# Turning activations by 32x32 blocks and transfers, and a new order of the opening, in a recurrence with two MLP blocks

## The edit

Block 1: the turn from dim to token order is made by VectorE transposes of 32x32 blocks into a buffer, and 16 transfers per unit put the blocks in their places in x; x's columns stand in a new order, which the weights' rows and columns follow on the host. Block 2: each chunk of x is block-transposed by VectorE, and 16 transfers per unit fill x_t, from which the MLP's input is split. The last residual writes the columns back in the output's order in three instructions. The opening's loads, stages and the plan of the first unit stand in another order; keys and queries have a semaphore each; identity and causal mask are one load; 12 more warm-up matmuls stand after the first keys.

```diff
+SQ = 32
+BLOCKS = P // SQ
+LINE = KD * SQ
+TURNED = 16 * BLOCKS * BLOCKS
...
-    out = [("gate", 0), ("load", 0), ("gate", 1)] + pre(0) + [("scale", 0), ("gate", 2), ("score", 0), ("keys", 0)]
-    out += pre(1) + [("column", 0), ("mask", 0)] + pre(2) + [("part", 0), ("part", 1), ("part", 2), ("score", 1), ("sums", 0)]
...
+    out = [("gate", 0), ("gate", 1)] + pre(0) + [("gate", 2), ("score", 0), ("keys", 0), ("unread", 12)]
+    out += pre(1) + [("mask", 0)] + pre(2) + [("scale", 0), ("score", 1), ("sums", 0), ("keys", 1), ("column", 0)]
...
-TURN_AT = [(2, 4, 6), (1, 1, 3)] + [(0, 1, 2)] * (NU - 3) + [(-4, -3, -2)]
+TURN_FIRST_AT = (1, 2, 3)
...
-    for s, what, g in ((1, "high", 2), (2, "weight", 3), (4, "high", 4), (5, "weight", 5)):
+    for s, what, g in ((0, "scale", 2), (1, "high", 2), (1, "column", 2), (2, "high", 3), (3, "low", 3),
+                       (5, "high", 4), (6, "high", 5), (7, "low", 5)):
...
+    for k, s in enumerate(TURN_FIRST_AT):
+        then.setdefault(s, []).append(("turn", k))
     for u in range(NU):
...
+        then.setdefault(u * NF + (2 if u else 8), []).append(("stats", u))
...
-            then[made[u * PAIRS + k + 1]].append(("act", u * KD + k))
+            then[made[u * PAIRS + k + 1]] += [("act", u * KD + k), ("turn", u * KD + k)]
...
-STATS_AT, INPUT_AT, INPUT2_AT = 5, 7, 6
+STATS_AT, INPUT_AT, INPUT2_AT = 5, 7, 7
+
+TURN2_AT, TURN2_FIRST_AT = (0, 1, 2), (8, 9, 10)
...
                 if u:
-                    sy.wait_ge(s_turn, HC * u)
+                    sy.wait_ge(s_turn, KD * u)
...
+            def turn_rows(u):
+                b, c, chunks = UNITS[u]
+                sy.wait_ge(s_turn, KD * (u + 1))
+                for i in range(BLOCKS):
+                    for j in range(BLOCKS):
+                        src = blocks[i * SQ:(i + 1) * SQ, j, :, :, :].rearrange("p c k r -> p c (k r)")
+                        dst = x[j * SQ:(j + 1) * SQ, b, c:c + chunks, i * LINE:(i + 1) * LINE]
+                        engine.dma_start(dst, src).then_inc(s_x, 16)
+
+
+            def feed(r, n):
+                sy.wait_ge(s_turn2, n_turned(r, n))
...
+                for j in range(BLOCKS):
+                    for i in range(BLOCKS):
+                        engine.dma_start(lines2[i * SQ:(i + 1) * SQ, j, :, :, :],
+                                         blocks2[j * SQ:(j + 1) * SQ, i, :, :, :]).then_inc(s_x2, 16)
...
                 if m % PAIRS == 1:
                     fill_gaps(m // PAIRS - 1)
+                if m % PAIRS == 0 and m >= 2 * PAIRS:
+                    turn_rows(m // PAIRS - 2)
+            turn_rows(NU - 2)
             fill_gaps(NU - 1)
             token_weights(0)
+            turn_rows(NU - 1)
...
-                    if what == "turn":
-                        b, c0, _ = UNITS[m // HC]
-                        c, src = c0 + m % HC, hid_banks[BANK_AT[0][what, m]][:, 0:DIM].rearrange("p (k s r) -> p k s r", k=KD, s=2)
-                        ac.wait_ge(s_turn, m + 1)
...
+            def turn(m):
+                u, k = divmod(m, KD)
...
+                src = x_t[:, k, :].rearrange("p (c j t) -> p c j t", c=HC, t=SQ)
+                dst = blocks[:, :, :, k, :].rearrange("p j c r -> p c j r")
+                engine.transpose(dst, src).then_inc(s_turn)
+
+
+            def turn2(r, n, j):
+                b, c, _ = ALL[n]
...
+                src = x[:, b, c + j, :].rearrange("p (i k r) -> p i k r", i=BLOCKS, k=KD)
+                engine.transpose(blocks2[:, :, :, j, :], src).then_inc(s_turn2)
...
-                        engine.tensor_tensor(dst, acc[j][:, 0:DIM], x[:, b, c, :], ALU.add).then_inc(s_res)
+                        for to, at, src in zip(in_pairs(dst), in_pairs(acc[j][:, 0:DIM]), in_lines(x[:, b, c, :])):
+                            last = engine.tensor_tensor(to, at, src, ALU.add)
+                        last.then_inc(s_res)
...
-                    if what == "turn":
-                        te.wait_ge(s_const, 32)
-                        te.wait_ge(s_y_t, 2 * PAIRS * (m // HC + 1))
-                        te.wait_ge(s_gap, 96 * (m // HC + 1))
-                        bank_free(0, (what, m))
-                        cols = slice(m % HC * CH, (m % HC + 1) * CH)
-                        for k in range(KD):
-                            t = engine.transpose(hid_banks[BANK_AT[0][what, m]][:, k * P:(k + 1) * P], x_t[:, k, cols],
-                                                 ident[:, :])
-                        t.then_inc(s_turn)
...
-                        if n + 1 < NT and 0 <= f - INPUT2_AT < KD:
-                            block_input(r, n + 1, f - INPUT2_AT)
```

More of the change, by code:

```diff
@@ L108 @@
 LAST_SUMS_AT, LAST_OUTPUT_AT = 9, 10
-TURN_AT = [(2, 4, 6), (1, 1, 3)] + [(0, 1, 2)] * (NU - 3) + [(-4, -3, -2)]
-PARTS = {("decay", 5): 7, ("keyed", 5): 8}
+TURN_FIRST_AT = (1, 2, 3)
+PARTS = {("decay", 5): 6, ("invert", 5): 7, ("keyed", 5): 8}
 def stage_plan():
-    first, then = {0: [("invert", PAIRS)], 1: [("keyed", PAIRS), ("part", 6)]}, {}
+    first, then, after = {0: [("invert", PAIRS)], 1: [("keyed", PAIRS)]}, {}, {}
     for m in range(PAIRS + 1, ITEMS):
@@ L124, in stage_plan @@
         for what, at in zip(("decay", "invert", "keyed"), steps):
-            first.setdefault(at, []).append((what, m))
+            to = after if what == "invert" and PAIRS + 1 < m < 2 * PAIRS else first
+            to.setdefault(at, []).append((what, m))
             if (what, m) in PARTS:
-                first[at].append(("part", PARTS[what, m]))
+                to[at].append(("part", PARTS[what, m]))
     for m, s in enumerate(GROUPS_AT, PAIRS):
@@ L132, in stage_plan @@
     then[LAST_OUTPUT_AT] = [("product", m - 1)] + then.get(LAST_OUTPUT_AT, [])
-    for s, what, g in ((1, "high", 2), (2, "weight", 3), (4, "high", 4), (5, "weight", 5)):
+    for s, what, g in ((0, "scale", 2), (1, "high", 2), (1, "column", 2), (2, "high", 3), (3, "low", 3),
+                       (5, "high", 4), (6, "high", 5), (7, "low", 5)):
         then.setdefault(s, []).append((what, g))
-    for s, g in ((2, 2), (5, 4)):
+    for s, at in after.items():
+        then[s] = at + then.get(s, [])
+    for s, g in ((2, 2), (6, 4)):
         first[s].append(("low", g))
+    for k, s in enumerate(TURN_FIRST_AT):
+        then.setdefault(s, []).append(("turn", k))
     for u in range(NU):
[L138 to L141, removed]
+        then.setdefault(u * NF + (2 if u else 8), []).append(("stats", u))
     made = {m: s for s, at in then.items() for what, m in at if what == "product"}
@@ L186, in mix_plan @@
     plan[last + 1].append(("weight", 2 * KD + 1))
+    for j, f in enumerate(TURN2_FIRST_AT):
+        plan.setdefault(last + f, []).append(("turn", NU, j))
     b, g = B - 1, 2 * KD + 2
@@ L225, in bank_uses @@
             for what in () if r else PLAN.get(n * NF + f, ()):
-                if what[0] == "turn":
-                    use(what, two())
                 if what[0] == "sums" and what[1] + 1 < LATE or what[0] == "product" and what[1] + 2 >= LATE:
@@ L274, in build_program @@
         g_sb = sb("g_sb", [P, KD])
-        ident = sb("ident", [P, P])
+        consts = sb("consts", [P, P + CH])
+        ident, mask = consts[:, 0:P], consts[:, P:P + CH]
         mean = sb("mean", [P, P])
-        mask = sb("mask", [P, CH])
         least = sb("least", [P, CH])
@@ L325, in build_program @@
         s_f = [sem(f"s_f{i}") for i in range(LR)]
-        s_kq = [sem(f"s_kq{i}") for i in range(LR)]
+        s_k = [sem(f"s_k{i}") for i in range(LR)]
+        s_q = [sem(f"s_q{i}") for i in range(LR)]
         s_v = [sem(f"s_v{i}") for i in range(LR)]
@@ L362, in n_in, with n_fed, n_lines, n_turned @@
             return (r * NT + n) * KD + k + 1
-        def n_fed(r, n, k=KD - 1):
-            return n_in(r, n - NU, k)
+        def n_fed(n, k=KD - 1):
+            return n * KD + k + 1
+        def n_lines(r, n):
+            return r * NU + n - NU + 1
+        def n_turned(r, n, j=HC - 1):
+            return (n_lines(r, n) - 1) * HC + j + 1
         def n_t(r, t):
@@ L435, in y_rows, with act_lines @@
             return [x_t[lo:hi, p - 1, :] if p else y_s[lo:hi, :] for lo, hi in HEADS]
+        blocks2 = blocks[:, :, :, :, :].rearrange("p j c k r -> p (j c k r)").rearrange(
+            "p (i k c t) -> p i k c t", i=BLOCKS, k=KD, c=HC)
+        lines2 = x_t[:, :, :].rearrange("p k t -> p (k t)").rearrange("p (j k c t) -> p j k c t", j=BLOCKS, k=KD, c=HC)
+        def act_lines(half, n, k):
+            return half[:, n % 2, k, :].rearrange("p (c j t) -> p j c t", c=HC, j=BLOCKS)
         block = base.enter_context(nc.Block())
@@ L469, in load_gates, with load_keys, load_queries @@
                 engine.dma_start(fs[:, i, 0:w], f_t[b, p, :, t]).then_inc(s_f[i], 16)
-            def load_rows(m, dst, src):
+            def load_keys(m):
                 b, c, chunks, p, i = item(m)
                 t, w = slice(c * CH, (c + chunks) * CH), chunks * CH
[L474 to L478, removed]
```

(139 more changed lines are left out.)

57 lines of the change are left out of this document (24 added, 33 removed).

## What the kernel has to compute

```python
def _attn_ref(q, k, v, f_logit):          # 4 x 8 heads x 768 tokens x 48, f32
    f = 1.0 / (1.0 + np.exp(-f_logit))
    for t in range(S):
        state = f[:, :, t, :, None] * state + np.einsum('bhd,bhe->bhde', k[:, :, t], v[:, :, t])
        y[:, :, t] = np.einsum('bhd,bhde->bhe', q[:, :, t], state)
    return y

def _moe_ref(x, g_ln, w_ch1, w_ch2):      # x: 4 x 768 x 384; w_ch1: 384 x 1536
    mu = np.mean(x, axis=-1, keepdims=True)
    var = np.mean((x - mu) ** 2, axis=-1, keepdims=True)
    xn = (x - mu) / np.sqrt(var + 1e-06) * g_ln
    return x + np.maximum(xn @ w_ch1, 0.0) @ w_ch2

def _moe2_ref(x, w_tok1, w_tok2, w_ch1, w_ch2):
    xt = x.transpose(0, 2, 1)
    h = np.maximum(xt @ w_tok1, 0.0) @ w_tok2
    u = x + h.transpose(0, 2, 1)
    return u + np.maximum(u @ w_ch1, 0.0) @ w_ch2
```

## Where the time went without the edit

| | |
|---|---|
| median of 3 runs | 808.36 us (808.34 to 808.6) |
| profiled execution | 810.0 us, span 808.2 us |
| PE busy | 786.1 us (97%) |
| DVE, ACT, POOL busy | 416.9 (52%), 227.8 (28%), 52.1 us (6%) |
| DVE pass over 128x384 (L975) | 550 ns each |
| ACT copies of a turn (L705, L707) | 406 and 257 ns, 24 of each |
| idle before L1253 and its weight load | 4.5 and 6.6 us |

### One profiled run, no edit

One profiled execution on the slowest core, in us unless ns is written; L12 is line 12 of the kernel. 1 busy time (PEld: TensorE's weight loads), 2 busy tenths in 40 slices (PEclk: granted clock), 3 DMA queues, 4 the chain that ended last, 5 costly groups with the idle time before them and its releaser, 6 DMA issues.

```text
span 808.2 us, 13067 instructions
## 1 busy us (share of the span) xinstructions
PE 786.1 (97%) x5430; PEld 750.0 (93%) x5430; DVE 416.9 (52%) x816; ACT 227.8 (28%) x475; POOL 52.1 (6%) x58
## 2 busy tenths in 40 slices
PE   7988999999999999999999999999999999999997
PEld 5687898999999999999999999999999999999997
DVE  7896689766677666774354365422222222222221
ACT  3643333232233232232431232312121212121210
POOL 2330111010000000000000000000000000000000
PEclk9999999999999999999999999999999999999999
DMA  9912212212121221200202220000000000000000
GB/s 244 261 41 63 78 40 69 65 44 67 41 67 50 58 67 40 69 1 8 79 1 79 79 79 1 1 30 1 30 1 30 1 29 1 30 1 30 1 30 33
DMA packets 37332, 39.21 MB, mean 49 GB/s; under 512 B 16017, under 2 KB 34705, under 8 KB 37265
## 3 DMA queue, kind: packets, MB, share of 16 engines
q1 hardware_dynamic: 36720, 37.50, 16.3%
q10 hardware_dynamic: 544, 0.79, 0.3%
HBM read 32.38 MB, written 4.72 MB: 46 GB/s over the span
## 4 chain that ended last, share of the span: by engine, by line
PE 85%; DVE 8%; issue 4%; ACT 1%; DMA 1%; SPq 0%; POOL 0%; DVEq 0%; ACTq 0%; POOLq 0%
PE bank L1253 12%; PE bank L1274 12%; PE bank L1255 12%; PE bank L1254 12%; PE bank L1276 12%; PE bank L1275 12%; PE bank L1198 2%; PE bank L1169 2%; PE bank L1160 2%; PE bank L1184 1%; DVE scores L912 1%; DVE fs L844 1%; PE bank L1337 1%; PE bank L1335 1%; PE bank L1336 1%
## 5 line engine op out<-in xcount | busy, mean ns | idle before, releaser
L961 DVE SCALAR_TENSOR_TENSOR hid_lo<-bank,hid_hi 128x384 fp32r<-128x384 f32 x192 | 106.7, 556 | 285.0 <-ACT hid_hi L741 284.4
L741 ACT ACTIVATE hid_hi<-bank 128x384 fp32r<-128x384 f32 x192 | 94.5, 492 | 446.2 <-PE bank L1255 446.2
L1253 PE MATMUL bank<-act_hi,w_hi 128*128 128x384 f32 x576 | 195.2, 339 | 4.5 <-DVE hid_lo L961 3.5
L1274 PE MATMUL bank<-w_hi,hid_hi 128*128 128x384 f32 x576 | 197.0, 342 | 0.0
L1255 PE MATMUL bank<-act_hi,w_lo 128*128 128x384 f32 x576 | 193.1, 335 | 0.0
L1276 PE MATMUL bank<-w_hi,hid_lo 128*128 128x384 f32 x576 | 192.9, 335 | 0.0
L1275 PE MATMUL bank<-w_lo,hid_hi 128*128 128x384 f32 x576 | 192.8, 335 | 0.0
L1254 PE MATMUL bank<-act_lo,w_hi 128*128 128x384 f32 x576 | 192.6, 334 | 0.0
L1253 PEld LDWEIGHTS bank<-act_hi,w_hi 128*128 128x128 f32 x576 | 108.2, 188 | 6.6 <-DVE hid_lo L961 4.1
L1274 PEld LDWEIGHTS bank<-w_hi,hid_hi 128*128 128x128 f32 x576 | 108.2, 188 | 0.7 <-issue 0.7
L1254 PEld LDWEIGHTS bank<-act_lo,w_hi 128*128 128x128 f32 x576 | 108.4, 188 | 0.0
(11 more groups left out here) (73 smaller groups left out, 682.2 us busy)
## 6 DMA issues: line engine op xcount, KB each, us to landing
fs<-in_f_t SPq DMA_DIRECT2D x32, 168.0 KB, 2.5
ks<-in_k_t SPq DMA_DIRECT2D x32, 168.0 KB, 2.7
qs<-in_q_t SPq DMA_DIRECT2D x32, 168.0 KB, 3.4
vs<-in_v_n SPq DMA_DIRECT2D x32, 144.0 KB, 3.2
w_raw<-in_m_ch SPq DMA_DIRECT2D x6, 768.0 KB, 4.6
out<-o_sb SPq DMA_DIRECT2D x24, 192.0 KB, 2.0
w_raw<-in_w_ch SPq DMA_DIRECT2D x5, 768.0 KB, 10.8
t_raw<-in_w_tok SPq DMA_DIRECT2D x2, 768.0 KB, 5.4
```

The lines of the kernel that those rows point to most:

```text
L741: engine.activation(hid_hi[:, t % HID, 0:w], src, ACT.Relu).then_inc(s_hid_hi)
L961: engine.scalar_tensor_tensor(hid_lo[:, t % HID, 0:w], src, 0.0, hid_hi[:, t % HID, 0:w].bitcast(F32), ALU.max, ALU.subtract).then_inc(s_hid)
L1253: engine.matmul(pb, w1_hi[:, k, cols], hi, start=k == 0, stop=False)
L1274: engine.matmul(dst, hid_hi[:, i, cols], w2_hi[:, f, :], start=f == 0, stop=False)
```

## Expected

TensorE was taken to bound almost the whole span, except the opening and block 1's first unit. 808.4 - 16 (transposes) - 3 (opening and first unit) + 1.2 (collisions, tail) = 790.6 us; predicted 790.5 us, range 786 to 795.

## Timing with the edit

Run time went down by 2.3%.

The changed kernel takes 790.72 us (median of 4, 789.45 to 793.17) against 808.48 us (median of 4): 17.8 us less, a ratio of 0.977 with a 95% interval of 0.9746 to 0.9793. VectorE is busy 436.3 us (416.9 before), ScalarE 215.7 us (227.8), and the DMA packets grow from 37332 to 57667.

A forecast was written before the change was run, and what follows sets the result against it.

The forecast's parts named there:

- main step: Blocks 1 and 2: 144 transposes leave TensorE at 0.109 us each, -15.7 us, taken as -16 with weight loads of neighbours.
- The work moved to VectorE: VectorE gets 48 block transposes of 128x384 at 0.55 us each, and two more instructions per output residual.
- Those transfers: SyncE's queue: 256 new transfers, 16 holding it 7 to 10 us against some 35 us of a unit; they fit.
- The step on the first unit: Block 1's first unit: gap transfers issued earlier than 69.1 us regain some of TensorE's lost 4.9 us; -3 us with opening.
- The step on the opening: Opening: bytes stay the same, gap transfer takes 5.6 us behind the weights, so new order gives little; -3 us with first unit.
- The term of 1 us for collisions on VectorE: Added VectorE work, three transposes landing at 40 to 60 us where it is 96% busy: collisions cost 1 us.
- way to a slower kernel: Unit boundaries: 16 issues delay loads or rows land late, statistics wait; 3 us in 8 units and block 2, about 815 us.
- The tail: End of the kernel, where each output residual gets two more VectorE instructions: it should cost 0.2 us.

## Afterwards

### Why the prediction was right, and which steps of it missed

The forecast was 790.5 us, within 786 to 795 us, and the time is 790.72 us. Its main step held in cause and size. Smaller ones missed, and that their errors offset each other is luck.

The main cause: 144 transposes of 128x128 left TensorE, which has almost no idle time to put them in. Nine in a row held the chain of waits for 0.98 us in the kernel before, 0.109 us each, which gave 15.7 us; the forecast took 16. With 72 unread transposes put back in block 1 the changed kernel took 798.54 us, with 72 put back in block 2 it took 799.46 us, 7.8 and 8.7 us more, 16.5 us together. Counted in the units where they stand, which leaves out what varies in the opening and behind the last matmul, they cost 6.7 and 8.0 us, 14.8 us together (the sum is of unrounded times). Block 2 shows it most plainly: a unit went from 38.50 to 37.44 us, and with nine unread transposes it went back to 38.44 us.

The work moved to VectorE was to be hidden, and it nearly was. A block transpose of 128x384 takes 571 ns, where 0.55 us was assumed. With 21 of the 24 left out in block 1 the kernel took 790.09 us; units 2 to 5 did not change and unit 1 was 0.6 us shorter. The Trainium skill, "VectorE: DVE Perf Modes", section "The three transpose paths", says that VectorE's transpose works on 32x32 blocks only while TensorE's does the full 128x128. The trace agrees in that the blocks here need a second step: 16 transfers per unit put them in place, landing 1.9 us after issue at the median. Those transfers were taken at 7 to 10 us of SyncE's queue per unit; they took 10.0 to 10.9 us. The units, 34 to 56 us long, have room for them: TensorE shows no idle time from 440 to 770 us.

The step on the first unit failed in its mechanism. It said that the gap transfers of the next unit (they move the y rows that ScalarE can't write in place) could go earlier, as the turns come earlier, and that this would bring back part of the 4.9 us TensorE lost there. They went later: at 71.7 instead of 69.1 us, because the 16 new issues hold the queue from 58.7 to 69.5 us ahead of them. Yet TensorE gained. Of the 2.4 us by which unit 0 became shorter, 1.2 us are its nine transposes (with them back it grew by that). The rest goes with the new order: with it undone, unit 0 took 57.1 instead of 55.5 us. Which part of the order does it no run separates.

The step on the opening said that with the same bytes to load a new order gives little; it put opening and first unit together at -3 us. Between the two traces unit 0 starts 2.2 us earlier, and it is 1.2 us shorter beyond its transposes: 3.4 us, so the size was about right, but most of it came from where little was expected. The loads weren't the whole of it. In the kernel before, VectorE's third scan of the second item took 1.15 us and its product of the keys 1.16 us, each beside a product of queries on GpSimd, where the changed kernel takes 0.40 and 0.55 us with the two apart. These 1.4 us are most of the 1.7 us by which the first y is complete earlier (22.5 instead of 24.2 us). Its gap transfers, which end the wait for the first MLP input, start that much earlier and more, the last of them 2.7 us. That reading rests on the two traces; no run puts the overlap alone back.

With the order undone and the block transposes kept, the kernel took 796.05 us, 5.3 us more. That is a loss of that order beside the new semaphores, and larger than the gain: unit 0 started at 37.3 us there, 36.1 us in the kernel before. A weight product stood ahead of the second item's scores and waited 4.4 us for a gain vector of 1.5 KB that landed 9.4 us after its issue, and the granted clock averaged 0.66 from 10 to 20 us against 1.00 in the changed kernel. In the kernel before the same wait was 1.1 us, off the chain that ended last, with a clock of 0.83. The Trainium skill, "DMA: Bandwidth & Descriptors", section "Issuing engines are not separate DMA queues", says that transfers begun by any engine run on the same 16 DMA engines and interleave. The traces agree with it: issued from ScalarE's queue after a 768 KB weight piece and beside SyncE's loads the gain landed after 7.7 us in the kernel before, and issued first it landed after 2.6 us.

The term of 1 us for collisions on VectorE was too small, and it looked at the wrong work. The statistics moved from step 4 to step 2 in most units, so 2 us of VectorE work stand directly ahead of the mask and sums of the group at step 3, and TensorE waits up to 0.7 us there. With the statistics back at step 4 the longest such wait was 0.2 us and units 2 to 5 took 0.37 to 0.50 us less each, 1.7 us together. That is why these units gained only 0.44 to 0.63 us where nine transposes are worth 1.0 us. With the 0.6 us of unit 1 above this makes 2.3 us. The whole kernel's time did not show the move (790.62 us), as its runs scatter over 4 us. The forecast named the statistics only in its way to a slower kernel, as something that might wait for late rows; the rows were not late, as VectorE was idle before none of the 24 chunks' statistics. Its 815 us for that way counts 3 us at eight boundaries (790.6 + 24); with block 2's, which it names as well, the sum is 839 us.

One gain was in no term. Unit 7 became 1.6 us shorter than its transposes explain: before, the statistics stood at its step 0 and TensorE waited 1.6 us for a split of x behind them; after, that wait is gone. This too rests on the two traces alone.

The two traces differ by 20.1 us: 14.8 us are the transposes, 2.2 us the earlier start, 1.2 us the rest of unit 0, 1.6 us the rest of unit 7, and the remaining 0.3 us is spread over the others. The medians differ by 17.8 us; the 2.3 us between come from which executions were traced. The tail did as forecast: the last residual takes 0.53 us of the chain in three instructions (0.56 us in one before) and 0.16 us of issue between, 0.1 us more.

### What to carry to other kernels

Where one engine is full, price what leaves it by the gap that it holds in the chain of waits (0.109 us here, not the listed 0.27 us), and count it once for each instance: that gave 15.7 us, and putting the work back cost 16.5 us by the medians and 14.8 us by the units. Work given to a half-busy engine is free only if it doesn't stand directly ahead of what the full engine waits for next, so look for a step between two groups; moving 2 us of statistics by two steps was worth 0.4 us in each of four units, while 1.7 us of transposes in other steps of them cost nothing. Undoing a part of a change in the new kernel prices it there, and not always what it gained: compare the run's trace with the kernel before too, as 5.3 us here stood against 3.4 us. In an opening, look at which engine the chain runs through before you name a wait as its cause; a wait of 4.4 us for a load of 1.5 KB set one opening, and one of 1.1 us for the same load set nothing in the other.

### What the runs showed that was not expected

- Two of the 32 products of keys on VectorE run beside a product on GpSimd in the kernel before, for 0.4 and 0.7 us, and take 814 and 1157 ns; the other 30 take 548 ns. The changed kernel has one such, of 1735 ns, at 41.1 us.
- With the same opening, unit 0 starts at 33.9 us in the trace with a granted clock of 1.00 from 20 to 40 us, at 34.2 and 34.3 us in those with 0.83 in one half of it, and at 34.6 and 35.3 us in those with 0.70 and 0.71 from 30 to 40 us. The changed kernel's executions go the same way: a mean clock of 0.999 in those of 789.45 and 789.86 us, 0.996 in those of 791.58 and 793.17 us.
- A wait and the lower granted clock add up: six matmuls took 5.49 us right behind a wait of 4.4 us and 2.79 us later in the same run.
- 16 transfers of 36 KB with rows of 384 bytes or less hold SyncE's queue for 10.9 us, 0.68 us each, though each lands 1.9 us after its issue at the median; the 168 KB loads beside them take 0.31 to 0.52 us to issue.
- Leaving 12 us of VectorE work out of a kernel in which VectorE was 73% busy (58.0 of 80 us) changed units 2 to 5 by less than 0.05 us, while moving 2 us of it changed each by 0.4 us.
